# Reordering the last round of a fused attention and two-layer expert kernel, and one x piece a unit later

## The chip, the cores and the metric

The kernel runs on one core of a Trainium2 chip. The metric is the device time of one execution in microseconds (us). The core's engines are PE (TensorE, matmuls), DVE (VectorE), ACT (ScalarE), POOL (GpSimd) and SP (SyncE, which here issues the transfers). Each engine has its own queue of instructions and works it off in order; they meet through semaphores.

## The reference

```python
# windowed attention: 4 batches, 8 heads, 576 positions, 64 columns a head, window 64
attn = softmax(where(mask, q @ k.T / 8, -1e9)) @ v      # -> x [2304, 512]
# one dense layer pair
h = x @ w_in                                            # [2304, 2048]
x = where(h > 0, h, exp(min(h, 0)) - 1) @ w_out         # [2304, 512]
# 8 experts, weighted for each token by a balanced gate P (8 rounds of row and column scaling)
out = sum_e P[:, e:e+1] * (maximum(x @ w1[e], 0) @ w2[e])
```

## The kernel before, in words

**Attention** is done in 48 units of three 64-position blocks, in a software pipeline over n. In step n, PE makes the scores of unit n (L1307, L1314), the values of unit n - 4 (L1330) and turns the probabilities of unit n - 3 (L1340); ACT takes the exps of unit n - 1 (L757) and copies the turned probabilities of unit n - 3 out of PSUM (L766); POOL normalizes unit n - 2 (L584, `norm`); DVE does reductions and small sums (L981 to L1000). Between these, work for the next phase is laid in by tables. `ATT_X` says at which n a piece of x is prepared: `x_hi` on ACT (L743) rounds it, `x_lo` on DVE (L965) makes the remainder one step later, and SP's `store_x` (L476) writes it out in that later step. `ATT_X_SUMS` says at which n POOL makes the sums that some pieces need (`x_sum`, L623 to L637). For chunk 0 the piece (0, 6) and its sum (L637) stand at the same n = 36.

**The products** that follow run in 60 rounds (20 weight groups x 3 token chunks of 768). A round multiplies 2 x 2 blocks with seven products in place of eight (a fast matrix multiplication), up (x times w1, `up_step`) and down (times w2, `down_step`). Each product is 12 matmuls of 384 columns: every fp32 operand is split in a rounded part (`hi`) and a remainder (`lo`), and three of the four cross terms are made, for two PSUM banks and two halves of the depth. PE's stream in window w alternates: up step s of round w, then down step s of round w - 1. The last window (w = 60) has only the seven down products of round 59.

**What feeds a down product.** DVE turns the result of the up products into the activation in four quarters (`act_f`, L1083), and into four sums (`s3`, `s1`, `s2`, `s4`; L1015, L1019, L1025, L1031). Of each of the seven operands ACT makes the rounded part (`hi`, L809) and DVE the remainder (`lo`, L1008). After a down product DVE adds two PSUM banks into the accumulator `yacc` (`add_y`, L1103). The banks are used in turn, so a product waits for the `add_y` of the product two before it. Steps 0, 1 and 3 start their banks anew (`FRESH`); steps 2, 4, 5 and 6 add onto what the banks hold. Each `add_y` also waits for the one before it.

**The order around the change** is written out by hand: `IN_PLACE` for the order of `hi` and `lo`, and a list of calls for DVE in each window. At the end of window 59 DVE does `s3`, `s1`, `lo`, `act_f(59, 3)`, `s2`, `add_y(58, 6)`; in window 60 `lo`, `lo`, `s4`, `add_y(59, 0)`, `add_y(59, 1)`, and so on. SP then writes chunks 0 and 1 of the output whole (L550), and chunk 2 by quarters of 384 KB as they are complete (L555): H11 after step 1, H22 after step 4, H21 after step 5, H12 after step 6.

Of the kernel before, what the change touches and what calls it, by code (L numbers as in the profile page):

```python
# [8 lines left out]
ALU = mybir.AluOpType  # L9
# [13 lines left out]
STEPS = 7  # L23
FRESH = (0, 1, 3)

IN_PLACE = (0, 5, 1, 2, 3, 4, 6)

FIRST_REST = (0, 1, 5, 2, 3, 4, 6)


def build_program(nc, q, k, v, w_in, w_out, w_gate, w1, w2, out):
# [29 lines left out]
    CHUNKS = 3  # L61
# [78 lines left out]
    with ExitStack() as ctx:  # L140
# [3 lines left out]
        def sem(name):  # L144
            return ctx.enter_context(nc.semaphore(name))
# [88 lines left out]
        def staged_in(step):  # L234
# [2 lines left out]
            return [piece for n, piece in enumerate(STAGED[-STAGES:], len(STAGED) - STAGES)  # L237
                    if n % STAGES * 2 * QN < last and (n % STAGES + 1) * 2 * QN > first]

        def rests(r, step):  # L240

            return STEPS * r + (FIRST_REST if r == 0 else IN_PLACE).index(step) + 1

        def hq(r, quarter):
            return hb[:, r % 2, quarter, :]
# [86 lines left out]
        s_hi_done = sem("s_hi_done")  # L332
        s_lo_done = sem("s_lo_done")
        d_done = sem("d_done")
        y_read = sem("y_read")
        y_copied = sem("y_copied")

# [65 lines left out]
        for cc in POOL_SUMS:  # L403
            first = units_of(cc) + VALUE_LAG + 1

            for step, at in enumerate((0, 1, 4, 5, 6, 7, 9)):
                ATT_X[first + at] = (cc, step)
            for n, at in enumerate((0, 3, 4, 9)):
                ATT_X_SUMS[first + at] = (cc, n)
# [16 lines left out]
        def y_count(r, step):  # L426

            n = STEPS * r - len(COPY_STEPS) * len([i for i in COPIED if i < r])
            if r in COPIED:
                return n + len([i for i in range(step + 1) if i not in COPY_STEPS])  # L430
            return n + step + 1

        def wait_y(engine, r, step):

# [8 lines left out]
        def _(sp):  # L443
# [104 lines left out]
            for c1 in range(CHUNKS - 1):  # L548
                wait_y(sp, ROUNDS - CHUNKS + c1, 6)
                sp.dma_start(rows[:, :, c1 * CT:(c1 + 1) * CT], yacc[:, :, c1 * CT:(c1 + 1) * CT]).then_inc(stored, 16)  # L550
            for quarter, step in ((H11, 1), (H22, 4), (H21, 5), (H12, 6)):
                th, kh = quarter // 2, quarter % 2
                first = (CHUNKS - 1) * CT + th * HT
                wait_y(sp, ROUNDS - 1, step)
                sp.dma_start(rows[:, 2 * kh:2 * kh + 2, first:first + HT], yq(CHUNKS - 1, quarter)).then_inc(stored, 16)  # L555
            sp.wait_ge(stored, 16 * (CHUNKS + 3))

        @block.gpsimd
        def _(pool):
# [149 lines left out]
        def _(act):  # L709
# [85 lines left out]
                snap(r, 3, H22)  # L795

            def hi(r, p):
                step = IN_PLACE[p]
                if r >= 1:

                    act.wait_ge(d_done, STEPS * (r - 1) + step + 1)
                elif p == 0:

                    act.wait_ge(valued, UNITS)
                if p < 3:
                    wait_f(act, r, (1, 2, 4)[p])
                else:
                    act.wait_ge(s_added, 4 * r + (3, 1, 2, 4)[p - 3])
                nc.scalar.activation(ss[:, step, 0, :], hq(r, HOME[step]), ACT.Copy).then_inc(s_hi_done, 1)  # L809

            def elu_exp(r, i):
# [141 lines left out]
        def _(dve):  # L953
# [49 lines left out]
                    x_lo(*ATT_X[n - 1])  # L1003

            def lo(r, p):
                step = IN_PLACE[p]
                dve.wait_ge(s_hi_done, STEPS * r + p + 1)
                nc.vector.tensor_tensor(ss[:, step, 1, :], hq(r, HOME[step]), ss[:, step, 0, :].bitcast(F32),  # L1008
                                        ALU.subtract).then_inc(s_lo_done, 1)
# [75 lines left out]
            def add_y(r, step):  # L1085
                if r in COPIED and step in COPY_STEPS:
                    return
                c = r % CHUNKS
                acc = yq(c, (H11, H11, H21, H22, H22, H21, H12)[step])
                dve.wait_ge(d_done, STEPS * r + step + 1)  # L1090
                if r < CHUNKS and step in COPY_STEPS:
                    nc.vector.tensor_copy(acc, d_banks(r, step)).then_inc(y_read, 1)
                    return

                if r in COPIED:
                    wait_y(dve, r, {1: 0, 4: 3, 5: 2}[step])
                elif r - CHUNKS in COPIED and step == 6:
                    wait_y(dve, r - CHUNKS, 6)
                if y_count(r, step) > 1:
                    dve.wait_ge(y_read, y_count(r, step) - 1)  # L1100
                if SCALE_WINDOW <= r < SCALE_WINDOW + CHUNKS:
                    dve.wait_ge(y_scaled, r - SCALE_WINDOW + 1)
                nc.vector.tensor_tensor(acc, d_banks(r, step), acc, ALU.add).then_inc(y_read, 1)  # L1103
# [98 lines left out]
            for w in range(ROUNDS + 1):  # L1202
                r, before = w, w - 1
                up, down = w < ROUNDS, w >= 1
                if down:
                    lo(before, 2)
                if before == 0:
                    lo(before, 1)
                    s2(before)
                if down:  # L1210
                    lo(before, 3)
                    s4(before)
                gate_work(w, 0)
                if down:
                    add_y(before, 0)
                if up and w > 0:
                    add_c(r, 1, 1, H11)
                    turn_logits(w)
                if down:
                    add_y(before, 1)  # L1220
                if down:
                    lo(before, 4)
                x_piece(w, 0)
                if r < FF_ROUNDS and down:
                    lo(before, 5)
                if up:
                    act_f(r, 0)
                if r >= FF_ROUNDS:
                    lo(before, 5)
                x_piece(w, 1)  # L1230
                gate_work(w, 1)
                if up and w > 0:
                    lo(r, 0)
                gate_work(w, 2)
                if down:
                    add_y(before, 2)
                    lo(before, 6)
                x_piece(w, 2)
                gate_work(w, 3)
                if down:  # L1240
                    add_y(before, 3)
                if SCALE_WINDOW - 1 <= w < SCALE_WINDOW - 1 + CHUNKS:
                    scale_y(w - (SCALE_WINDOW - 1))
                if up:
                    add_c(r, 4, 3, H22)
                x_piece(w, 3)
                if w == 0:
                    lo(r, 0)
                gate_work(w, 4)
                if w == 0:  # L1250
                    add_c(r, 5, 3, H21)
                if up:
                    if r >= FF_ROUNDS:
                        act_f(r, 1)
                if down:
                    add_y(before, 4)
                if r < FF_ROUNDS:
                    act_f(r, 1)
                if w >= GATE_WINDOW:
                    x_piece(w, 4)  # L1260
                if up:
                    if w > 0:
                        add_c(r, 5, 3, H21)
                    if w < GATE_WINDOW:
                        x_piece(w, 4)
                    gate_work(w, 5)
                    if r >= FF_ROUNDS:
                        act_f(r, 2)
                if down:
                    add_y(before, 5)  # L1270
                if r < FF_ROUNDS:
                    act_f(r, 2)
                x_piece(w, 5)
                if w == 0:

                    s3(r)
                    act_f(r, 3)
                    s1(r)
                elif up:
                    s3(r)  # L1280
                    s1(r)
                    lo(r, 1)
                    act_f(r, 3)
                    s2(r)
                if down:
                    add_y(before, 6)
                gate_work(w, 6)
                x_piece(w, 6)

        @block.tensor  # L1290
        def _(pe):
# [48 lines left out]
                        last = nc.tensor.transpose(probt_ps(u)[:, i, :], prob[:, u % PROBS, i, :], ident[:])  # L1340
                    last.then_inc(prob_turned, 1)

            def product(banks, step, w_parts, place, x_parts, done, between=None):
                for j in range(2):
                    bank = banks[:, j, :]
                    for kt in range(2):
# [5 lines left out]
                        if j == 1 and kt == 0 and between is not None:  # L1352
# [3 lines left out]
                                         skip_group_check=True)  # L1356
                        last = nc.tensor.matmul(bank, w_parts[:, step, 1, cols], hi, start=False, stop=kt == 1,  # L1357
                                                skip_group_check=True)
                last.then_inc(done, 1)

            def up_step(r, step):
# [28 lines left out]
            def down_step(r, step):  # L1390
# [2 lines left out]
                if c == 0:  # L1393
                    pe.wait_ge(w_lo_done[1], STEPS * g + step + 1)

                if step >= 2:
                    wait_y(pe, r, step - 2)
                elif r > 0:
                    wait_y(pe, r - 1, step + STEPS - 2)
                else:  # L1400
                    pe.wait_ge(x1_done, UNITS)
                product(d_banks(r, step), step, w2t, step, ss, d_done, between=lambda: down_hop(r + 1, step))

            def hop(w, step):

# [65 lines left out]
            for w in range(ROUNDS + 1):  # L1471
                for step in range(STEPS):
# [4 lines left out]
                        up_step(w, step)  # L1477
                    if w >= 1:
                        down_hop_read(w, step)
                        down_step(w - 1, step)  # L1480


_INPUTS = ["q", "k", "v", "moe_w_in", "moe_w_out", "moe2_w_gate", "moe2_w1", "moe2_w2"]
# [24 lines left out]
```

## Time and profile before

| what | value |
|---|---|
| median of 3 runs | 1888.43 us (1887.8 to 1891.03) |
| the profiled execution | 1889.7 us; its span 1887.9 us |
| mean granted TensorE clock | 0.997 of full speed |
| PE busy | 1861.3 us (99%), 11640 matmuls |
| DVE busy | 1507.5 us (80%) |
| ACT busy | 836.6 us (44%) |
| POOL busy | 657.9 us (35%) |

The times of the rows are in us from the start of the span. A row of a timeline gives the start, the duration, the engine, the line, the operation, out<-in and the shape; in brackets stands the idle time before it and what ended it. Durations of pipelined instructions overlap a little, so the distance of two starts tells the pace. In an answer for one line the durations are in ns.

### The profile page before, as it was taken

The numbers are of one execution on the slowest core, as the hardware profiler recorded it, in microseconds if no ns is written. First come the engines' busy times: TensorE is split into PE (matmuls) and PEld (weight loads), VectorE is DVE, ScalarE is ACT, GpSimd is POOL, SyncE is SP. The second block draws the span as 40 slices with busy tenths as digits, with TensorE's granted clock in tenths as the row PEclk, the third lists the DMA queues.
The fourth block names the chain that finished last, engine by engine and source line by source line (L and its number), as shares of the span: only waits on it lengthen the run. The fifth ranks groups of instructions, "written<-read, shape, count | busy, mean of one in ns | idle before, by whom it ended". The sixth has DMA issues, their size and how long they took to land.

```text
span 1887.9 us, 31368 instructions
## 1 busy us (share of the span) xinstructions
PE 1861.3 (99%) x11640; PEld 1827.6 (97%) x11640; DVE 1507.5 (80%) x1834; ACT 836.6 (44%) x1401; POOL 657.9 (35%) x513
## 2 busy tenths in 40 slices
PE   8999999999999999999999999999999999999998
PEld 6688999999999999999999999999999999999998
DVE  5778777879998897877878878787788787787877
ACT  6876655656574524333334333343333333432422
POOL 6645233233433344233342433332323324233220
PEclk9999999999999999999999999999999999999999
DMA  9884766663557675666666666657666666666654
GB/s 254 289 319 158 249 213 208 218 231 115 206 191 250 236 254 197 243 226 208 219 226 216 211 226 225 224 206 245 217 222 215 222 224 208 226 227 210 215 189 151
DMA packets 96654, 414.75 MB, mean 220 GB/s; under 512 B 9576, under 2 KB 10744, under 8 KB 96504
## 3 DMA queue, kind: packets, MB, share of 16 engines
q1 hardware_dynamic: 96504, 412.74, 63.9%
q8 instruction: 95, 1.56, 0.3%
q14 instruction: 55, 0.45, 0.1%
HBM read 374.88 MB, written 37.82 MB: 219 GB/s over the span
## 4 chain that ended last, share of the span: by engine, by line
PE 91%; DVE 3%; issue 2%; DMA 1%; ACT 1%; POOL 1%; SPq 0%; DVEq 0%; ACTq 0%; POOLq 0%
PE ps L1350 30%; PE ps L1355 29%; PE ps L1357 29%; PE ps L1314 1%; PE ps L1330 1%; PE ps L1340 1%; DMA scratch<-k_dram 1%; DMA wraw<-moe_w_out_dram 1%; DVE xs L965 1%; DVE hb L1076 0%; DVE yacc L1103 0%; DVE ss L1008 0%; POOL scratch L584 0%; ACT ss L809 0%; PE ps L1307 0%
## 5 line engine op out<-in xcount | busy, mean ns | idle before, releaser
L809 ACT ACTIVATE ss<-hb 128x768 fp32r<-128x768 f32 x420 | 346.6, 843 | 696.3 <-DVE hb L1083 367.2
L1350 PE MATMUL ps<-xs,w1t 128*128 128x384 f32 x1680 | 563.3, 335 | 9.6 <-DVE xs L965 4.4
L1350 PE MATMUL ps<-ss,w2t 128*128 128x384 f32 x1680 | 562.2, 335 | 1.3 <-DVE ss L1008 1.0
L1355 PE MATMUL ps<-xs,w1t 128*128 128x384 f32 x1680 | 563.2, 335 | 0.0
L1357 PE MATMUL ps<-xs,w1t 128*128 128x384 f32 x1680 | 562.1, 335 | 0.0
L1355 PE MATMUL ps<-ss,w2t 128*128 128x384 f32 x1680 | 562.0, 335 | 0.0
L1357 PE MATMUL ps<-ss,w2t 128*128 128x384 f32 x1680 | 561.8, 334 | 0.0
L1103 DVE TENSOR_TENSOR yacc<-ps,yacc 128x768 f32<-128x768 f32 x396 | 377.6, 953 | 171.1 <-PE ps L1357 166.8
L1008 DVE TENSOR_TENSOR ss<-hb,ss 128x768 fp32r<-128x768 f32 x420 | 394.2, 954 | 17.1 <-ACT ss L809 12.2
L613 POOL TENSOR_TENSOR w1t<-wraw,w1t 128x512 fp32r<-128x512 f32 x140 | 188.9, 1362 | 476.9 <-DVE ss L1008 316.5
L613 POOL TENSOR_TENSOR w2t<-wraw,w2t 128x512 fp32r<-128x512 f32 x140 | 188.2, 1363 | 435.0 <-DVE hb L1031 226.4
L1350 PEld LDWEIGHTS ps<-xs,w1t 128*128 128x128 f32 x1680 | 315.6, 188 | 13.5 <-issue 7.1
L1350 PEld LDWEIGHTS ps<-ss,w2t 128*128 128x128 f32 x1680 | 316.1, 188 | 2.1 <-DVE ss L1008 1.3
L1355 PEld LDWEIGHTS ps<-ss,w2t 128*128 128x128 f32 x1680 | 316.0, 188 | 0.2 <-issue 0.2
L1355 PEld LDWEIGHTS ps<-xs,w1t 128*128 128x128 f32 x1680 | 315.6, 188 | 0.5
L1357 PEld LDWEIGHTS ps<-ss,w2t 128*128 128x128 f32 x1680 | 316.0, 188 | 0.0
L1357 PEld LDWEIGHTS ps<-xs,w1t 128*128 128x128 f32 x1680 | 315.9, 188 | 0.0
L971 DVE TENSOR_TENSOR hb<-ps,hb 128x768 f32<-128x768 f32 x180 | 172.1, 956 | 135.2 <-PE ps L1357 131.3
L747 ACT ACTIVATE hb<-ps 128x768 f32<-128x768 f32 x180 | 144.5, 803 | 77.3 <-PE ps L1357 75.6
L1083 DVE SCALAR_TENSOR_TENSOR hb<-hb,pb 128x768 f32<-128x768 f32 x126 | 141.0, 1119 | 2.9
L590 POOL TENSOR_TENSOR wraw<-wraw 128x512 f32<-128x512 f32 x40 | 53.2, 1331 | 192.1 <-DVE hb L1031 189.4
L722 ACT ACTIVATE w2t<-wraw 128x512 fp32r<-128x512 f32 x140 | 86.8, 621 | 70.8 <-PE ps L1357 70.8
(96 smaller groups left out, 1285.7 us busy)
## 6 DMA issues: line engine op xcount, KB each, us to landing
xs<-x_store SPq DMA_DIRECT2D x388, 768.0 KB, 4.3
wraw<-moe_w_dram SPq DMA_DIRECT2D x32, 1024.0 KB, 7.0
x_store<-xs SPq DMA_DIRECT2D x32, 768.0 KB, 4.6
pb<-p_store SPq DMA_DIRECT2D x24, 384.0 KB, 4.1
x_store<-w2t SPq DMA_DIRECT2D x10, 768.0 KB, 4.3
scratch<-q_dram SPq DMA_DIRECT2D x16, 288.0 KB, 5.1
scratch<-k_dram SPq DMA_DIRECT2D x16, 288.0 KB, 7.0
scratch<-v_dram SPq DMA_DIRECT2D x16, 288.0 KB, 7.4
```

The costliest lines, as they stand in the source:

```text
L590: nc.gpsimd.tensor_tensor(wtmp[i][:, 0], w_quarter(i, 0, 1), w_quarter(i, 0, 0), ALU.subtract) \
L613: nc.gpsimd.tensor_tensor(pair2(wt[i][:, step, 1, :]), w_operand(i, step), pair2(wt[i][:, step, 0, :].bitcast(F32)), ALU.subtract) \
L722: nc.scalar.activation(pair2(wt[i][:, step, 0, :]), w_operand(i, step), ACT.Copy) \
L747: nc.scalar.activation(pair2(hq(r, quarter)), c_banks(r, step), ACT.Copy).then_inc(c_snap, 1)
L809: nc.scalar.activation(ss[:, step, 0, :], hq(r, HOME[step]), ACT.Copy).then_inc(s_hi_done, 1)
L971: nc.vector.tensor_tensor(pair2(hq(r, quarter)), c_banks(r, step), pair2(hq(r, quarter)), ALU.add) \
L1008: nc.vector.tensor_tensor(ss[:, step, 1, :], hq(r, HOME[step]), ss[:, step, 0, :].bitcast(F32), ALU.subtract).then_inc(s_lo_done, 1)
L1083: nc.vector.scalar_tensor_tensor(h, src, 0.0, weight, ALU.max, ALU.mult).then_inc(f_done, 1)
L1103: nc.vector.tensor_tensor(acc, d_banks(r, step), acc, ALU.add).then_inc(y_read, 1)
L1350: nc.tensor.matmul(bank, w_parts[:, step, 0, cols], hi, start=step in FRESH and kt == 0, stop=False, skip_group_check=True)
L1355: nc.tensor.matmul(bank, w_parts[:, step, 0, cols], lo, start=False, stop=False, skip_group_check=True)
L1357: last = nc.tensor.matmul(bank, w_parts[:, step, 1, cols], hi, start=False, stop=kt == 1, skip_group_check=True)
```

## The change

Three things are done. In the last round the seven down products come in the order 0, 3, 2, 5, 4, 1, 6, the operands are prepared in the order 0, 5, 3, 2, 4, 1, 6, and DVE's list for the end of window 59 and for window 60 is written anew; SP writes the quarters in the order in which they are complete now (H21, H22, H11, H12). The last product signals after its first bank too; DVE adds the two banks of that product as two operations, and SP writes them as two transfers of 192 KB. In attention, the piece (0, 6) is prepared at n = 37 and not at n = 36; its sum stays at n = 36.

```diff
+LAST_DOWN = (0, 3, 2, 5, 4, 1, 6)
+LAST_PIECES = (0, 5, 3, 2, 4, 1, 6)
...
-            for step, at in enumerate((0, 1, 4, 5, 6, 7, 9)):
+            for step, at in enumerate((0, 1, 4, 5, 6, 7, 9 if cc else 10)):
                 ATT_X[first + at] = (cc, step)
...
-            for quarter, step in ((H11, 1), (H22, 4), (H21, 5), (H12, 6)):
+            for quarter, step in ((H21, 5), (H22, 4), (H11, 1)):
...
+            first = (CHUNKS - 1) * CT
+            sp.wait_ge(half_read, 1)
+            sp.dma_start(rows[:, 2, first:first + HT], yq(CHUNKS - 1, H12)[:, 0]).then_inc(stored, 16)
+            wait_y(sp, ROUNDS - 1, 6)
+            sp.dma_start(rows[:, 3, first:first + HT], yq(CHUNKS - 1, H12)[:, 1]).then_inc(stored, 16)
...
             def hi(r, p):
-                step = IN_PLACE[p]
+                step = pieces(r)[p]
...
-                if p < 3:
-                    wait_f(act, r, (1, 2, 4)[p])
+                if step in (0, 5, 1):
+                    wait_f(act, r, {0: 1, 5: 2, 1: 4}[step])
                 else:
-                    act.wait_ge(s_added, 4 * r + (3, 1, 2, 4)[p - 3])
+                    act.wait_ge(s_added, 4 * r + {3: 1, 4: 2, 2: 3, 6: 4}[step])
...
+                if r == ROUNDS - 1 and step == 6:
+                    dve.wait_ge(half_done, 1)
+                    dve.wait_ge(y_read, y_count(r, step) - 1)
+                    nc.vector.tensor_tensor(acc[:, 0], d_banks(r, step)[:, 0], acc[:, 0], ALU.add).then_inc(half_read, 1)
+                    dve.wait_ge(d_done, STEPS * r + STEPS)
+                    nc.vector.tensor_tensor(acc[:, 1], d_banks(r, step)[:, 1], acc[:, 1], ALU.add).then_inc(y_read, 1)
+                    return
+                dve.wait_ge(d_done, STEPS * r + down_order(r).index(step) + 1)
...
+                if before == ROUNDS - 1:
+                    add_y(before, 0)
+                    lo(before, 3)
+                    act_f(before, 3)
+                    add_y(before, 3)
+                    lo(before, 4)
+                    add_y(before, 2)
+                    lo(before, 5)
+                    s4(before)
+                    add_y(before, 5)
+                    lo(before, 6)
+                    add_y(before, 4)
+                    add_y(before, 1)
+                    add_y(before, 6)
+                    break
...
+                elif w == ROUNDS - 1:
+                    s3(r)
+                    s1(r)
+                    lo(r, 2)
+                    lo(r, 1)
+                    s2(r)
...
+                    if j == 0 and half is not None:
+                        last.then_inc(half, 1)
...
-                        down_step(w - 1, step)
+                        down_step(w - 1, down_order(w - 1)[step])
```

## Rows read from the trace of the kernel before

**Rows 1.** The page, busy time, share of the span and instructions of each engine

```profile
PE 1861.3 (99%) x11640; PEld 1827.6 (97%) x11640; DVE 1507.5 (80%) x1834; ACT 836.6 (44%) x1401; POOL 657.9 (35%) x513
```

**Rows 2.** Timeline of PE in the tail: start, duration, line, operation, idle before

```profile
1865.38 0.33 PE L1350 MATMUL ps<-ss,w2t 128*128 128x384 f32 x1
...
1867.46 0.33 PE L1350 MATMUL ps<-ss,w2t 128*128 128x384 f32 x1
...
1870.70 0.44 PE L1350 MATMUL ps<-ss,w2t 128*128 128x384 f32 x1 [1.00 <-DVE ss L1008]
...
1873.40 0.41 PE L1350 MATMUL ps<-ss,w2t 128*128 128x384 f32 x1 [0.34 <-DVE yacc L1103]
...
1883.70 0.34 PE L1357 MATMUL ps<-ss,w2t 128*128 128x384 f32 x1
```

**Rows 3.** Timeline of DVE in the tail

```profile
1864.37 0.95 DVE L1015 TENSOR_TENSOR hb<-hb 128x768 f32<-128x768 f32 x1
...
1868.83 0.95 DVE L1103 TENSOR_TENSOR yacc<-ps,yacc 128x768 f32<-128x768 f32 x1
1869.70 1.81 DVE L1008 TENSOR_TENSOR ss<-hb,ss 128x768 fp32r<-128x768 f32 x2
1871.43 0.95 DVE L1031 TENSOR_TENSOR hb<-hb 128x768 f32<-128x768 f32 x1
1872.30 2.01 DVE L1103 TENSOR_TENSOR yacc<-ps,yacc 128x768 f32<-128x768 f32 x2
...
1884.08 0.96 DVE L1103 TENSOR_TENSOR yacc<-ps,yacc 128x768 f32<-128x768 f32 x1 [1.13 <-PE ps L1357]
```

**Rows 4.** Timeline of ACT in the tail

```profile
1872.48 0.85 ACT L809 ACTIVATE ss<-hb 128x768 fp32r<-128x768 f32 x1 [1.15 <-DVE hb L1031]
```

**Rows 5.** The last transfer: SP's timeline, its landing, DMA in 40 slices of 1885 to 1887.9

```profile
1885.07 0.37 SPq L555 DMA_DIRECT2D out_dram<-yacc  x1
...
DMA to landing us min/median/max: 2.5/2.5/2.5
...
DMA  1000000000000499999999999997300000000000
```

**Rows 6.** Copies of 192 columns from PSUM on DVE, ns min/median/max

```profile
L1000 DVE COPY yacc<-ps x48: 329/348/358, 14.3 to 116.0; 128x192 f32<-128x192 f32 x48
```

**Rows 7.** Timeline of ACT in attention, n = 36

```profile
79.37 0.49 ACT L766 ACTIVATE scratch<-ps 128x384 f32<-128x384 f32 x1 [0.18 <-PE ps L1340]
81.82 0.84 ACT L743 ACTIVATE w2t<-yacc 128x768 fp32r<-128x768 f32 x1 [1.95 <-POOL yacc L637]
```

**Rows 8.** Timeline of POOL, n = 36 and 37

```profile
79.92 1.80 POOL L637 TENSOR_TENSOR yacc<-yacc,pb 128x768 f32<-128x768 f32 x1
81.69 0.82 POOL L584 TENSOR_TENSOR scratch<-scratch 128x384 f32<-128x384 f32 x1
```

**Rows 9.** Timeline of PE in attention: n = 38, 39, 40, 41 and 45

```profile
84.08 0.57 PE L1330 MATMUL ps<-scratch 128*64 128x64 f32 x12 [1.84 <-ACT scratch L766]
...
84.96 0.33 PE L1307 MATMUL ps<-scratch 128*128 128x384 bf16 x1
...
88.00 0.53 PE L1307 MATMUL ps<-scratch 128*128 128x384 bf16 x1
...
90.35 0.33 PE L1307 MATMUL ps<-scratch 128*128 128x384 bf16 x1
...
98.15 0.33 PE L1307 MATMUL ps<-scratch 128*128 128x384 bf16 x1
```

**Rows 10.** Windows: busy time by engine, granted clock (PEclk), DMA share, GB/s

```profile
86.40:90.00 3.60, 3.60 (x43) 2.66 (x41) 1.75 (x6) 1.67 (x9) 1.86 (x2) 0.65 1.02 369
1869.50:1870.70 1.20, 0.20 (x2) 0.00 (x0) 1.20 (x3) 1.20 (x3) 0.00 (x0) 1.00 0.00 0
```

**Rows 11.** The k loads issued from 60 to 110 us: issue in ns, landing

```profile
L450 SPq DMA_DIRECT2D scratch<-k_dram x4: 492/628/1194, 64.8 to 84.6; - x4
...
DMA to landing us min/median/max: 4.8/7.4/9.6
```

More of the change, by code:

```diff
@@ L238, in staged_in, with pieces, down_order @@
                     if n % STAGES * 2 * QN < last and (n % STAGES + 1) * 2 * QN > first]
+        def pieces(r):
+            return LAST_PIECES if r == ROUNDS - 1 else IN_PLACE
+        def down_order(r):
+            return LAST_DOWN if r == ROUNDS - 1 else tuple(range(STEPS))
         def rests(r, step):
-            return STEPS * r + (FIRST_REST if r == 0 else IN_PLACE).index(step) + 1
+            return STEPS * r + (FIRST_REST if r == 0 else pieces(r)).index(step) + 1
         def hq(r, quarter):
@@ L334, in build_program @@
         d_done = sem("d_done")
+        half_done = sem("half_done")
+        half_read = sem("half_read")
         y_read = sem("y_read")
@@ L430, in y_count @@
                 return n + len([i for i in range(step + 1) if i not in COPY_STEPS])
-            return n + step + 1
+            return n + down_order(r).index(step) + 1
         def wait_y(engine, r, step):
@@ L555, in _ @@
                 sp.dma_start(rows[:, 2 * kh:2 * kh + 2, first:first + HT], yq(CHUNKS - 1, quarter)).then_inc(stored, 16)
-            sp.wait_ge(stored, 16 * (CHUNKS + 3))
+            first = (CHUNKS - 1) * CT
[3 more added lines that the diff above has]
+            sp.dma_start(rows[:, 3, first:first + HT], yq(CHUNKS - 1, H12)[:, 1]).then_inc(stored, 16)
+            sp.wait_ge(stored, 16 * (CHUNKS + 4))
         @block.gpsimd
@@ L1005, in lo @@
             def lo(r, p):
-                step = IN_PLACE[p]
+                step = pieces(r)[p]
                 dve.wait_ge(s_hi_done, STEPS * r + p + 1)
@@ L1089, in add_y @@
                 acc = yq(c, (H11, H11, H21, H22, H22, H21, H12)[step])
-                dve.wait_ge(d_done, STEPS * r + step + 1)
+                if r == ROUNDS - 1 and step == 6:
[6 more added lines that the diff above has]
+                dve.wait_ge(d_done, STEPS * r + down_order(r).index(step) + 1)
                 if r < CHUNKS and step in COPY_STEPS:
@@ L1341, in attention, with product @@
                     last.then_inc(prob_turned, 1)
-            def product(banks, step, w_parts, place, x_parts, done, between=None):
+            def product(banks, step, w_parts, place, x_parts, done, between=None, half=None):
                 for j in range(2):
@@ L1394, in down_step @@
                     pe.wait_ge(w_lo_done[1], STEPS * g + step + 1)
-                if step >= 2:
-                    wait_y(pe, r, step - 2)
+                at = down_order(r).index(step)
+                if at >= 2:
+                    wait_y(pe, r, down_order(r)[at - 2])
                 elif r > 0:
-                    wait_y(pe, r - 1, step + STEPS - 2)
+                    wait_y(pe, r - 1, at + STEPS - 2)
                 else:
                     pe.wait_ge(x1_done, UNITS)
-                product(d_banks(r, step), step, w2t, step, ss, d_done, between=lambda: down_hop(r + 1, step))
+                product(d_banks(r, step), step, w2t, step, ss, d_done, between=lambda: down_hop(r + 1, step),
+                        half=half_done if r == ROUNDS - 1 and step == 6 else None)
             def hop(w, step):
```

## The prediction

> **What bounds the kernel now.** I read the page first: TensorE (PE) is busy 99% of the span [rows 1], so nothing that shortens another engine's work alone can matter. Only three things can: time in which PE stands idle, time in which it runs at the lower clock, and the stretch after its last matmul. The diff touches two places, so I read the timelines of all engines there: the last 25 us, and attention between 76 and 100 us, where the last x piece of chunk 0 is made.
>
> In the tail the reader is to see three holes. A product of 12 matmuls takes 2.08 us (1865.38 to 1867.46). The seven down products of the last round start at 1867.46, and the last matmul gives way at 1883.70 + 0.17 = 1883.87 [rows 2]: 16.41 us for 7 x 2.08 = 14.56 us of work, so 1.85 us are lost. The rows name the places: the second product (step 1) starts at 1870.70 where 1869.54 was possible (1.16 us), because it waits for VectorE's remainder (`lo`), which ends at 1869.70 + 0.95 = 1870.65 [rows 3]. The third (step 2) starts at 1873.40, about 0.5 us late, because `add_y(59, 0)` runs only at 1872.30. The first matmul after each hole is slow; that is the other 0.2 us. After the last product come the add (1884.08, 0.96 us), the issue at 1885.07, and a landing after 2.5 us [rows 3, 5]: 4.0 us from 1883.87 to the end of the span at 1887.9.
>
> In attention, PE waits 1.84 us before the value matmuls at 84.08 [rows 9]. Behind it: ScalarE (ACT) sat from 79.8 to 81.82 in front of the x piece (0, 6), waiting for GpSimd's (POOL) sum for that piece, 79.92 to 81.72 [rows 7, 8]. The exps and the copy that PE needs are queued behind it. After the hole the granted clock falls, with a mean of 0.65 between 86.4 and 90 [rows 10], a mix of the 1.2 and 2.4 GHz levels. Starts of a unit's first matmul (L1307) show its price: 84.96, 88.00, 90.35 [rows 9], so 5.39 us for two units, where the four units from 90.35 to 98.15 take 1.95 us each: 1.5 us lost.
>
> **The change part by part.**
>
> *The piece one unit later.* `x_hi(0, 6)` moves from n = 36 to 37. No instruction is added; the piece's `x_lo` and its store move to n = 38. ACT now does the exps of n = 37 at 79.8 (that input is ready), then copies the transposed probabilities as soon as PE has turned them (81.3), and has the copy done at 81.8. The value matmuls of n = 38 then start at 82.17 instead of 84.08. `x_hi` follows at 81.8, when POOL's sum ends at 81.72, so it waits for nothing. What is late next? POOL's norm at 81.69 + 0.83 [rows 8] is ready at 82.52, and PE turns that unit at 82.67: a margin of 0.15 us. `x_lo` lies on VectorE (DVE) at 83.3 behind a copy that waits for PE anyway. Going on so, unit by unit at 1.94 us, the first matmul of n = 39 comes at 83.05 instead of 84.96 (1.9 us earlier), and with no hole no loss of clock, so that of n = 41 comes at 86.93 instead of 90.35: 3.4 us. The store goes past one pair of q/k loads on SyncE's (SP) queue; its issue stays near 84, since the loads' wait ends at 82.3. The stage slot is next needed at n = 45, over 10 us on. Term: -1.9 us for the hole, -1.5 us for the clock. Bounds: if the same wait reappears at the next release, 0; at most the whole 3.4 us.
>
> *The order of the last round.* Removed ahead of the second product on DVE is only `act_f(59, 3)`; `lo` of step 3 takes its slot. Step 3 needs `s3`, done at 1864.37 + 0.95 = 1865.32 [rows 3]; ACT starts such a `hi` 0.1 us after its operand (1872.38 to 1872.48) [rows 3, 4], so the operand is ready at 1866.3 and `lo` costs DVE 0.1 us of waiting. Then the second product waits for `add_y(58, 6)`, now 1868.83 and then 1868.93 to 1869.88: start 1869.95 instead of 1870.70. `add_y(59, 0)` follows directly (1870.0 to 1870.95), not behind two `lo` and `s4`, so the third product starts without a hole at 1872.15. Walking on at 0.87 us a DVE operation: `lo` of step 2 is done at 1871.8; the fourth product (step 5) needs the add of step 3, done 1873.6 against 1874.2; the sixth (step 1) needs the add of step 5, done 1878.2 to 1878.4 against 1878.4; the seventh needs the add of step 4, done 1880.2 against 1880.5. So the margins are thin, 0 to 0.3 us in two places, but none breaks. A first matmul is slow once, not twice. PE's end: 1869.95 + 6 x 2.08 + 0.11 = 1882.54. Term: -1.3 us (bounds -0.8, if both thin margins break, and -1.85, all holes gone).
>
> *The last add by halves.* Half one needs six matmuls of the last product (1881.7) and `add_y(59, 1)` (1881.8): done at 1882.3, hidden. What remains after PE's end is the second half. No row has a 384-column add from PSUM; the copies of 192 columns take 0.35 us [rows 6] and the add of 768 takes 0.96 [rows 3]. It lies between; the straight line gives 0.55 us. Term: -0.4 us (bounds 0 and -0.6). The rows decide it, but one rule speaks against cutting operations up: the Trainium skill (VectorE: DVE Perf Modes, The TRN2 errata) gives an operation reading PSUM 120 cycles beside one per column, so halves pay the fixed part twice. By it the half costs (120 + 384) / 0.96 GHz = 0.53 us, an estimate, and the sum would hardly move.
>
> *The last transfer by halves.* The 384 KB transfer lands in 2.5 us, of which the engines are busy some 16 of 40 slices of 0.0725 us: 1.15 us; the rest is issue and completion [rows 5]. Half the bytes save half the busy part, 0.5 us, if the earlier ones are out of the way: H11 is issued at 1881.8 and moves for 1.15 us, half one at 1882.4, and the last at 1883.4. Term: -0.4 us (bounds 0, fixed time only, and -0.6). SP has one more issue of 0.37 us, over before the last add ends.
>
> Sum of the tail: 1.3 + 0.4 + 0.4 = -2.1 us; the span's end moves from 1887.9 to 1885.8. With attention: -5.5 us. Between the two places PE has its own work in every step, so a shift at 90 us should arrive at the end whole. The profiled execution took 1889.7 us (span 1887.9), so its counterpart is 1884.2. It lies 1.3 us above the median 1888.43, about one such loss of clock; taken from the median the sum would give 1882.9. I can't tell whether the median run holds the loss at 86 us, and take the middle: **1883.6 us**.
>
> **The rivals.**
>
> *The clock is not won (17%).* The hole of 1.84 us goes, but the 1.5 us of clock isn't in the median run, or is lost elsewhere. For: after the hole of 1.0 us at 1870 the granted clock stayed 1.00 [rows 10], so a hole doesn't always cost it, and the three runs lie 3.2 us apart. Against: the profiled run shows the loss plainly. Gain 4.0 us: 1884.4 from the median, 1885.7 from the profiled run; I take 1885.0. The Trainium skill (TensorE: Matmul & The Clock Gate, Part 1) says that the gate looks at activity with a phase of its own, so the same kernel differs from run to run; one trace can't show that.
>
> *The attention wait only moves (12%).* POOL's norm has a margin of 0.15 us, and loads have less time: a k load took up to 9.6 us (issued 84.6, landed 94.2) [rows 11] and is used at n = 45, now 98.15 [rows 9], then 94.7; issued at about 82.9 instead, it has 2.2 us to spare. If either is late by what was gained, the tail alone is left: 1886.3.
>
> *The tail gives half, or the halves don't overlap (7%).* A thin margin breaks twice, or the last transfer waits for the one before. Then -1.0 us in the tail: 1884.8.
>
> *Slower, through the loads (4%).* With the hole gone, transfers run into a queue already near full. The mechanism is one: from the point at which a q, k or v load lands over 2.2 us later than in the trace, PE waits at the pair's first unit; pairs 14 and 15 have three such loads, and a hole of the known size costs 1.84 + 1.5 = 3.35 us. Three of them: -5.5 + 10.05 = +4.6 us, 1893.0. Against: PE waited for no such load after the first few units of attention.
>
> **How the numbers follow.** The forecast, 60%: 1883.6, with a range of 1882.4 to 1884.8 from the two baselines. The rivals add 1885.0, 1884.8, 1886.3 and 1893.0. Leaving out the slower case and the outer part of the forecast's own spread gives 1881.5 to 1886.6. A measurement of this kernel can tell about 0.2% (3.8 us, 1884.65) from no change. Faster by more: nine tenths of 60%, half of 17%, some of 7%: 0.65. Slower: 0.04. Within: 0.31.
>
> **What would show it.** Right: no idle time of PE near 82 to 84 us, granted clock 1.00 from 84 to 90, ACT's `x_hi` after the copy of n = 37 without idle time; the second product 0.4 us after the first and no hole later; last add about 0.55 us, the last landing near 2.1 us. Wrong: a wait of PE on POOL's norm or on a k load between 82 and 100; PE's end later than 1883 less the shift; a last landing still at 2.5 us.

## The result

| | before | changed |
|---|---|---|
| median of 13 runs | 1888.43 us (1886.6 to 1892.73) | 1884.82 us (1881.18 to 1888.67) |
| the profiled execution | 1889.7 us, span 1887.9 us | 1884.82 us, span 1883.0 us |

The ratio is 0.9977, with a 95% interval of 0.9968 to 0.9986: 2.6 to 6.0 us faster with 4.3 in the middle, where 4.85 us was forecast. The two medians differ by 3.6 us, the two means by 4.3.

In the profile after, attention comes first. Timeline of PE, n = 37 to 41 (L1354 is the unit's first matmul, L1307 before; L1377 the value matmuls):

```profile
78.42 0.33 PE L1354 MATMUL ps<-scratch 128*128 128x384 bf16 x1
...
80.36 0.33 PE L1354 MATMUL ps<-scratch 128*128 128x384 bf16 x1
81.41 0.57 PE L1377 MATMUL ps<-scratch 128*64 128x64 f32 x12
82.30 0.33 PE L1354 MATMUL ps<-scratch 128*128 128x384 bf16 x1
...
84.24 0.33 PE L1354 MATMUL ps<-scratch 128*128 128x384 bf16 x1
...
86.18 0.33 PE L1354 MATMUL ps<-scratch 128*128 128x384 bf16 x1
```

The step is 1.94 us throughout; no bracket names a wait. The first matmul of n = 41 is at 86.18 where it was at 90.35 [rows 9]: 4.17 us, of which 0.75 us is an earlier start of this execution (POOL's sum runs at 79.16, before at 79.92 [rows 8]) and 3.42 us belongs to the hole and to the clock. The windows show the clock (PEclk is the third number from the right), and ACT's timeline the piece behind the copy of n = 37 with no idle time, as against [rows 7]:

```profile
82.00:86.00 4.00, 4.00 (x58) 2.99 (x59) 3.33 (x12) 3.67 (x20) 2.25 (x4) 1.00 1.05 419
86.00:90.00 4.00, 4.00 (x59) 2.99 (x58) 3.17 (x11) 3.62 (x13) 2.82 (x3) 1.00 1.03 289
```

```profile
80.56 0.49 ACT L783 ACTIVATE scratch<-ps 128x384 f32<-128x384 f32 x1 [0.44 <-PE ps L1387]
81.07 0.84 ACT L760 ACTIVATE w2t<-yacc 128x768 fp32r<-128x768 f32 x1
```

The tail, timelines of PE, DVE and SP, and the landing of the last transfer (L572):

```profile
1863.37 0.33 PE L1397 MATMUL ps<-ss,w2t 128*128 128x384 f32 x1
...
1865.91 0.41 PE L1397 MATMUL ps<-ss,w2t 128*128 128x384 f32 x1 [0.30 <-DVE yacc L1128]
...
1878.33 0.34 PE L1404 MATMUL ps<-ss,w2t 128*128 128x384 f32 x1
```

```profile
1876.62 0.96 DVE L1128 TENSOR_TENSOR yacc<-ps,yacc 128x768 f32<-128x768 f32 x1 [0.66 <-PE ps L1404]
1877.68 0.56 DVE L1111 TENSOR_TENSOR yacc<-ps,yacc 128x384 f32<-128x384 f32 x1
1878.70 0.56 DVE L1113 TENSOR_TENSOR yacc<-ps,yacc 128x384 f32<-128x384 f32 x1 [0.47 <-PE ps L1404]
```

```profile
1878.27 1.17 SPq L570 DMA_DIRECT2D out_dram<-yacc  x1
1879.48 0.43 SPq L572 DMA_DIRECT2D out_dram<-yacc  x1
...
DMA to landing us min/median/max: 3.2/3.2/3.2
```

From the start of the first down product to that of the last matmul it is 14.96 us, before 1883.70 - 1867.46 = 16.24 us [rows 2]: 1.28 us. One hole is left, the 0.3 us before the second product. The add that counts takes 0.56 us instead of 0.96. But the last transfer is issued 0.2 us after that add's end (1879.26), because SP still issued the half before it, and it lands (is complete) 3.2 us after its issue, where the whole quarter took 2.5 us [rows 5]. From the last matmul's start to the span's end it is 4.67 us, before 4.20. So in these two traces the tail as a whole gives only 0.8 us of the 2.1 expected. Together with 3.4 in attention and 0.75 at the start this is 5.0, against 4.9 us between the spans.

Two questions are left: why the transfer by halves didn't pay, and whether the median run wins the 1.5 us of clock that the profile shows.

### The profile page after: what moved, and what is told of

The parts are those of the page before. It is cut to its first block, busy times and chain, and to the rows that moved or that the text cites. A ratio compares the mean times of both kernels' runs of the same rounds, so it can differ in the third digit from the quotient of the medians.

```text
span 1883.0 us, 31370 instructions
## 1 busy us (share of the span) xinstructions
PE 1860.0 (99%) x11640; PEld 1826.9 (97%) x11640; DVE 1506.2 (80%) x1835; ACT 835.8 (44%) x1401; POOL 657.3 (35%) x513
## 4 chain that ended last, share of the span: by engine, by line
PE 93%; DVE 3%; issue 2%; ACT 1%; POOL 1%; DMA 0%; SPq 0%; DVEq 0%; ACTq 0%; POOLq 0%
PE ps L1397 30%; PE ps L1402 30%; PE ps L1404 30%; PE ps L1361 2%; PE ps L1387 1%; PE ps L1377 1%; DVE xs L982 1%; DVE hb L1093 0%; DVE ss L1025 0%; PE ps L1354 0%; DVE yacc L1128 0%; POOL scratch L601 0%; ACT ss L826 0%; DMA scratch<-k_dram 0%; PE ps L1468 0%
```

## Experiments

### The two parts alone

The moved piece alone, on the kernel before (`e_piece`):

```diff
-            for step, at in enumerate((0, 1, 4, 5, 6, 7, 9)):
+            for step, at in enumerate((0, 1, 4, 5, 6, 7, 9 if cc else 10)):
```

> The kernel before with one edit: the x piece (0, 6) at n = 37. Theory: the hole of 1.84 us and the loss of clock behind it go, 3.4 us at the first matmul of n = 41 and at the hole before n = 46, and the tail keeps its 4.0 us from PE's end to the span's end. Median 3.4 us below before. Rival (clock not won in an undisturbed median run): 1.9 us. Rival (wait only moves): 0, with a new hole of about 1.8 us between 82 and 100 us.

Measured: median 1885.74, ratio 0.9983 with a 95% interval of [0.9973, 0.9993] (brackets behind a ratio are this interval throughout), so 1.3 to 5.1 us with 3.2 in the middle. L1307 of n = 37 to 42 stand at 79.10, 81.04, 82.98, 84.92, 86.86 and 88.80, without a hole. The tail holds both old holes (1.00 and 0.34 us). The two forecasts of 3.4 and 1.9 us both lie in the interval; that the wait only moves is refuted.

The tail alone (`e_tail`), the changed kernel with that line put back:

```diff
-            for step, at in enumerate((0, 1, 4, 5, 6, 7, 9 if cc else 10)):
+            for step, at in enumerate((0, 1, 4, 5, 6, 7, 9)):
```

> The changed kernel with the piece (0, 6) back at n = 36: order, halves of add and transfer alone. Theory: from the start of the last round's first down product to PE's end 15.1 us (16.4 before), the last add 0.56 us, but the last landing 3.2 us after an issue that SP reaches 0.2 us late, so the tail in all gives 0.8 to 1.0 us. Rival (the landing was late by chance in the one profile): 2.1 us, with a last landing near 2.1 us after its issue.

Measured: median 1886.22, ratio 0.9986 [0.9975, 0.9997], 0.6 to 4.7 us, which holds both expected values. PE's part of the tail, from the first down product to the last matmul, is that of the changed kernel to 0.02 us. This trace has the hole in attention again, and it is the first to answer the second question. Timeline of PE, and the windows:

```profile
82.74 0.57 PE L1377 MATMUL ps<-scratch 128*64 128x64 f32 x12 [1.85 <-ACT scratch L783]
83.62 0.33 PE L1354 MATMUL ps<-scratch 128*128 128x384 bf16 x1
85.56 0.33 PE L1354 MATMUL ps<-scratch 128*128 128x384 bf16 x1
```

```profile
82.00:86.00 4.00, 3.26 (x48) 2.42 (x50) 2.93 (x12) 3.33 (x17) 1.66 (x2) 1.00 1.05 394
86.00:90.00 4.00, 4.00 (x62) 2.99 (x62) 2.63 (x10) 3.51 (x16) 3.38 (x3) 1.00 1.02 374
```

The same hole, 1.85 us, and the clock stays at its upper level; the next unit takes 1.94 us. The last transfer was issued at 1879.09, without a delay, and landed 2.7 us later: better than the 3.2 us of the first trace, but not the 2.1 us of the prediction. From the last matmul's start to the end it is 4.08 us, so this trace's tail gives 1.4 us against `before`.

### Both kernels again

No edit; a second trace of each (`e_same` the changed kernel, `e_before` the one before).

> The changed kernel once more, for a second trace. If the late landing of its last transfer (3.2 us in the first trace, 2.7 us with the same tail in the run without the moved piece) lies in the code, it is 2.7 to 3.2 us again; if it was chance, it can be 2.1 us, which the prediction had. SP's 1.17 us for the issue of the first half was chance if it is 0.4 us here.

> The kernel before once more, for a second trace. The hole of 1.8 us at n = 38 is there again; if the loss of clock behind it belongs to the hole, L1307 of n = 39 to n = 41 again takes 5.4 us; if it belongs to the single execution (the run with the tail alone had the hole and 3.9 us), either can come. Landing of the last transfer 2.4 to 2.9 us.

Measured: `e_same` 1882.94 us, span 1881.2. The issue of the first half takes 0.48 us, so 1.17 us was not a property of the code; the landing is 2.8 us, again over 2.5 us. `e_before` 1887.85 us, span 1886.1, with the hole and no loss of clock behind it:

```profile
82.50 0.57 PE L1330 MATMUL ps<-scratch 128*64 128x64 f32 x12 [1.84 <-ACT scratch L766]
83.38 0.33 PE L1307 MATMUL ps<-scratch 128*128 128x384 bf16 x1
85.32 0.33 PE L1307 MATMUL ps<-scratch 128*128 128x384 bf16 x1
```

Of the three traces with the hole of 1.84 us, one lost clock behind it. The stretch of 150 to 180 us, in which PE waits about 2.1 us for DVE's remainder of an x piece in all traces looked at, shows the same play in kernels that are equal there: a mean granted clock of 0.94 in `before` and in the first trace of the changed kernel, 1.00 in `e_same` and in `e_piece`:

```profile
150.00:180.00 30.00, 26.60 (x142) 25.66 (x140) 25.14 (x26) 20.80 (x30) 12.30 (x8) 0.94 0.50 167
```

```profile
150.00:180.00 30.00, 26.14 (x146) 24.89 (x145) 26.13 (x26) 20.10 (x29) 12.36 (x9) 1.00 0.54 173
```

The first is `before`, the second `e_same`. That the same code differs so agrees with the Trainium skill (TensorE: Matmul & The Clock Gate, Part 1), whose gate follows recent activity with a phase of its own; why it falls in one execution and not in another, these traces don't show.

The second question has a better answer than three traces. A loss has the same size each time: one that falls whole into a window of 5 us leaves a mean of 0.66 there, so it takes 0.34 x 5 = 1.7 us of full clock, 0.0009 of the mean over the span. Beside the one at 86 us, `before` has these two:

```profile
170.00:175.00 5.00, 5.00 (x22) 5.00 (x21) 4.18 (x4) 3.46 (x6) 3.58 (x3) 0.66 0.62 210
470.00:475.00 5.00, 5.00 (x20) 5.00 (x21) 4.97 (x6) 2.99 (x5) 2.43 (x1) 0.66 0.56 231
```

So the mean clock counts an execution's losses: three at 0.997 (`before`), two at 0.998 (`e_before` and the first trace of the changed kernel, at 165 and 465 us), one at 0.999 (`e_tail`), none at 1.000 (`e_same`, `e_piece`). Every execution has this mean on record, not only the profiled ones. In the 63 executions of the kernel before that are listed with it, in three series, it is 0.9976 on average, and none reaches 1.000; in the 13 of the changed kernel it is 0.9985, with two at 1.000, and in the 12 of `e_piece` 0.9988, with five at 1.000. That is about one loss fewer in an average execution of the changed kernel, where the forecast, by its middle between two baselines, had counted half of one. At the same mean clock the changed kernel's average lies 2.9 us (at 0.998, 6 executions against 27) and 3.5 us (at 0.999, 4 against 10) below that of before. Two limits: `e_tail`, with the hole, also has a little more clock (0.9981) than before, and the means don't tell at which of the three places a loss went.

### Is it ACT's wait for POOL's sum?

POOL's sum follows the piece to n = 37 (`e_sum_too`):

```diff
-            for n, at in enumerate((0, 3, 4, 9)):
+            for n, at in enumerate((0, 3, 4, 9 if cc else 10)):
```

> The changed kernel with POOL's sum for the piece (0, 6) moved to n = 37 too. If ScalarE's wait for that sum is the cause of the hole, it comes back one unit later (about 86 us if nothing else moves), 1.8 us long, and the kernel is 1.9 us slower than the changed one, 3.4 us if the clock falls behind the hole. If it was the place of the piece on DVE or SP, no hole comes back.

Measured: the hole comes back at n = 39, one unit later, with the same releaser, but it is 1.16 us long, not 1.84:

```profile
81.79 0.84 ACT L760 ACTIVATE w2t<-yacc 128x768 fp32r<-128x768 f32 x1 [1.28 <-POOL yacc L654]
```

```profile
84.05 0.57 PE L1377 MATMUL ps<-scratch 128*64 128x64 f32 x12 [1.16 <-ACT scratch L783]
```

The cause stands: ACT waits for POOL's sum, and PE's input is queued behind it. The expected price was too high, since ACT waits 1.28 us and not 1.95 here: POOL starts its sum 0.1 us after the first matmul of a unit on PE (79.88 against 79.81), where in `before` it was 0.75 us (79.92 against 79.17). Its time, median 1884.8, ratio 0.9979 [0.9969, 0.9989], can't be told from the changed kernel's: 1.2 us is below what the runs resolve.

### Where the last transfer's time goes

`e_one_transfer`, half adds and one transfer for H12:

```diff
-            sp.wait_ge(half_read, 1)
-            sp.dma_start(rows[:, 2, first:first + HT], yq(CHUNKS - 1, H12)[:, 0]).then_inc(stored, 16)
             wait_y(sp, ROUNDS - 1, 6)
-            sp.dma_start(rows[:, 3, first:first + HT], yq(CHUNKS - 1, H12)[:, 1]).then_inc(stored, 16)
-            sp.wait_ge(stored, 16 * (CHUNKS + 4))
+            sp.dma_start(rows[:, 2:4, first:first + HT], yq(CHUNKS - 1, H12)).then_inc(stored, 16)
+            sp.wait_ge(stored, 16 * (CHUNKS + 3))
```

> The changed kernel, H12 written by one transfer of 384 KB after the second half add. If two small transfers close behind each other are what lands late: issue of H11 and H12 0.37 us each, H12 issued within 0.1 us of the add's end, landing 2.5 us later, so the span from the last matmul to the end 3.5 us against 4.7 in the changed kernel: faster than it by 0.9 to 1.0 us. If the late landing has another cause (H11's transfer just ahead of it), the landing takes 3.2 us or more here too, and nothing is gained.

Measured: median 1883.51, ratio 0.9968 [0.9957, 0.9979]. Landing 2.4 us; from the last matmul to the end 3.83 us, 0.84 less than in the first trace of the changed kernel. By the times it is no slower than the changed kernel and may be faster; the intervals overlap. It leaves out the transfer by halves, the one part of the change for which the traces show no gain.

`e_order`, beside that the last add whole again (order and piece alone):

```diff
-                if r == ROUNDS - 1 and step == 6:
-                    dve.wait_ge(half_done, 1)
...
-                    return
```

> The changed kernel with the last add whole and the last transfer whole: order (and the piece) alone. Theory: PE's end as in the changed kernel; add 0.96 us, issue, landing 2.5 us: 4.0 us from the last product's end to the span's end, so 0.4 us slower than with half adds and one transfer, and 0.5 us faster than the changed kernel. Rival (half transfers pay): 0.8 us slower than the changed kernel.

Measured: median 1883.49, ratio 0.9978 [0.9966, 0.9991]; last add 0.96 us, landing 2.9 us, last matmul to end 4.72 us. The add behaves as expected; the landing is 0.4 us above the 2.5 us that I took as fixed. So one landing isn't a measure of another, not even for equal code. The times don't show the 0.4 us that the half adds should be worth: this median is that of `e_one_transfer` to 0.02 us, and so small a difference is below what they resolve.

`e_act_queue` issues the last half on ScalarE's queue, `e_act_first` the first half there and the last on SP's:

```diff
-            wait_y(sp, ROUNDS - 1, 6)
-            sp.dma_start(rows[:, 3, first:first + HT], yq(CHUNKS - 1, H12)[:, 1]).then_inc(stored, 16)
...
+            wait_y(act, ROUNDS - 1, 6)
+            act.dma_start(last, yq(CHUNKS - 1, H12)[:, 1]).then_inc(stored, 16)
```

```diff
-            sp.wait_ge(half_read, 1)
-            sp.dma_start(rows[:, 2, first:first + HT], yq(CHUNKS - 1, H12)[:, 0]).then_inc(stored, 16)
...
+            act.wait_ge(half_read, 1)
+            act.dma_start(first_half, yq(CHUNKS - 1, H12)[:, 0]).then_inc(stored, 16)
```

> The changed kernel, the last half (192 KB) issued on ScalarE's queue, which is idle then. If the small transfer lands late because SP's queue still has the one before it, issue follows the add by 0.1 us and the landing takes about 2.1 us: 0.6 to 1.3 us faster than the changed kernel. If half the bytes simply don't land sooner, the landing is 2.4 to 2.9 us.

> The changed kernel, the first half of H12 issued on ScalarE's queue, the last on SP's. If SP's queue held up the last issue, it follows the add within 0.1 us, and from its issue to the span's end 2.8 to 3.6 us pass, as for all others. Rival: a queue of its own for the half before it makes the last land at 2.1 us after issue.

Measured: issues within 0.1 us of the add's end in both, and landings of 3.3 and 3.4 us, as late as any. `e_act_queue`: median 1883.59, ratio 0.9973 [0.9963, 0.9983]; `e_act_first`, one execution: 1885.79 us. SP's queue isn't what holds the transfer up.

Last, the bytes themselves. `e_tiny_last` cuts the last transfer to 16 KB; `e_tiny_alone` leaves out the transfers of H11 and of the first half as well. Both leave part of the output unwritten, and each ran once:

```diff
-            sp.dma_start(rows[:, 3, first:first + HT], yq(CHUNKS - 1, H12)[:, 1]).then_inc(stored, 16)
+            sp.dma_start(rows[:, 3, first:first + 32], yq(CHUNKS - 1, H12)[:, 1, 0:32]).then_inc(stored, 16)
```

```diff
-            for quarter, step in ((H21, 5), (H22, 4), (H11, 1)):
+            for quarter, step in ((H21, 5), (H22, 4)):
...
-            sp.wait_ge(half_read, 1)
-            sp.dma_start(rows[:, 2, first:first + HT], yq(CHUNKS - 1, H12)[:, 0]).then_inc(stored, 16)
```

> The changed kernel, the last transfer cut from 192 KB to 16 KB (32 of 384 columns; the other columns of that block aren't written). If the bytes count in the landing, as the prediction had it, it comes at 1.6 to 1.9 us after the issue; if what is moved is hidden by a time of its own, 2.4 us or more, and 2.8 us or more to the span's end.

> As before, and the transfers of H11 and of the first half of H12 left out (those blocks aren't written), so that the 16 KB transfer stands alone for 3 us. If the transfers ahead of it delay its landing, it comes at 1.6 to 1.9 us here though it did not in the run with them; if it is fixed time, 2.4 us or more again.

Measured (the issue on SP, then its landing; first `e_tiny_last`, then `e_tiny_alone`):

```profile
1880.68 0.34 SPq L572 DMA_DIRECT2D out_dram<-yacc  x1
...
DMA to landing us min/median/max: 3.3/3.3/3.3
```

```profile
1880.45 0.34 SPq L570 DMA_DIRECT2D out_dram<-yacc  x1
...
DMA to landing us min/median/max: 1.4/1.4/1.4
```

A twelfth of the bytes lands no sooner than the 192 KB (3.3 us) with the two transfers ahead of it; alone it lands in 1.4 us. That looks as if what is in flight ahead decides, but the two traces differ in one thing more, which is told below. The traces side by side, in us (last matmul: from its start to the end of the span):

| last add, last transfer | landings | last matmul to end |
|---|---|---|
| whole, 384 KB (`before`, `e_before`, `e_piece`, `e_order`) | 2.5, 3.2, 2.7, 2.9 | 4.20, 5.03, 4.55, 4.72 |
| half, 384 KB (`e_one_transfer`, `e_sums_one`) | 2.4, 3.1 | 3.83, 4.53 |
| half, 192 KB (first trace, `e_same`, `e_tail`, `e_sum_too`) | 3.2, 2.8, 2.7, 3.3 | 4.67, 4.19, 4.08, 4.68 |
| half, 192 KB, ACT's queue used (`e_act_queue`, `e_act_first`) | 3.3, 3.4 | 4.66, 4.81 |

Means of the last column: 4.63, 4.18, 4.41. By them the half add saves its 0.4 us and the half transfer on top of it costs 0.2 us, but within a row the values lie up to 0.8 us apart. The busy share of the DMA engines shows what varies (40 slices of 0.1 us up to the span's end; first `e_one_transfer`, then the changed kernel's first trace):

```profile
DMA  0004999999999820000068989898989200000000
GB/s 15 31 15 169 384 399 384 384 415 369 353 369 384 307 62 15 31 31 15 31 230 323 430 338 399 338 415 323 415 338 338 62 0 0 0 0 0 0 0 0
```

```profile
DMA  9999941004999899999840000000000000000000
GB/s 384 369 369 353 353 154 46 31 15 154 399 338 415 323 400 354 384 353 399 323 154 31 15 31 15 31 31 15 31 15 31 31 0 0 0 0 0 0 0 0
```

From the last packet to the span's end it is 0.8 us in both. In the second, 1.1 us at 15 to 31 GB/s lie before that, about a sixteenth of the full rate, as if one of the 16 engines lagged; in the first there is none.

The traces say why one is late. A transfer is complete when 16 signals have come, one for each DMA engine, and a trace keeps the time of each. It also keeps single packets, and among them those of a queue that it names `instruction`: 95 in each trace, of 16 KB, each on one engine for 0.88 us or more. One of them falls into the tail of every trace, and takes 0.88 to 1.61 us there. In the view of the last 4 us of `e_tiny_last` it is this one, and nothing else moves in the nine empty slices behind the bytes of the other engines:

```profile
GB/s 399 338 415 338 399 323 415 323 415 307 292 140 108 178 0 0 0 0 0 0 0 0 0 3 5 3 0 0 0 0 0 0 0 0 0 0 0 0 0 0
...
q8 instruction: 1, 0.02, 1.6%
```

It runs from 1881.77 to 1882.79, and the last packets of the 16 KB transfer, of 128 bytes each, start at 1882.78. Set against the issue of the last transfer, in us:

| last transfer | end of the `instruction` packet | 15 signals by | the 16th |
|---|---|---|---|
| 384 KB: `before`, `e_one_transfer` | -1.8, -1.1 | 2.4, 2.4 | 2.5, 2.4 |
| 384 KB: `e_piece`, `e_order`, `e_sums_one`, `e_before` | 0.9, 1.1, 1.4, 1.4 | 2.4, 2.4, 2.5, 2.4 | 2.7, 2.9, 3.1, 3.2 |
| 192 KB: first trace, `e_same`, `e_tail` | -0.6, -0.9, -0.8 | 2.0, 1.9, 1.9 | 3.2, 2.8, 2.7 |
| 192 KB: `e_sum_too`, `e_act_queue`, `e_act_first` | 2.0, 2.0, 2.1 | 1.9, 1.9, 1.9 | 3.3, 3.3, 3.4 |
| 16 KB: `e_tiny_last` | 2.1 | 1.5 | 3.3 |
| 16 KB: `e_tiny_alone` | -0.7 | 1.4 | 1.4 |

Fifteen signals come at a time that the bytes set: 2.4, 1.9 and 1.4 us for 384, 192 and 16 KB, whatever is in flight ahead. So the half transfer does save its 0.5 us on fifteen engines. In rows two and four the sixteenth comes the later, the later the `instruction` packet ends. Where the packet ended before the issue, it depends on what follows. In `e_one_transfer` H11's sixteenth signal was 0.6 us late, but the engine had caught up when the last transfer began. The halves follow close behind each other, the engine passes its backlog on, and the last signal is still 0.8 to 1.1 us late. This also undoes the pair of 16 KB transfers: the packet ended 2.1 us after the issue in the one and 0.7 us before it in the other, so they don't show that the transfers ahead delay a landing. No run moved the packet, so this cause rests on fourteen traces that agree and not on an experiment. Why it comes when it does isn't known: in two traces of the kernel before it ended 1.8 us before the issue and 1.4 us after it.

### An attempt at more

`e_sums_one`: one transfer, and POOL's second and third sum a unit further apart, to take away the two holes of 1.0 us before L1340 and that of 0.74 us:

```diff
-            for step, at in enumerate((0, 1, 4, 5, 6, 7, 9 if cc else 10)):
+            for step, at in enumerate((0, 1, 4, 6, 7, 8, 10)):
...
-            for n, at in enumerate((0, 3, 4, 9)):
+            for n, at in enumerate((0, 3, 5, 9)):
```

> One transfer for H12 (with half adds), and in attention for both chunks the pieces at 0, 1, 4, 6, 7, 8, 10 and POOL's third sum one unit later, at 5. Theory: the two holes of 1.0 us before the turning of probabilities come from POOL doing its second and third sum in two units running, and that of 0.74 us from the ACT queue behind them; apart, they go, 2.0 to 2.7 us. With the transfer, 2.5 to 3.5 us faster than the changed kernel. Rival: POOL has no room anyway and the holes only move; then 0.5 to 1 us.

Measured: median 1888.79, ratio 1.0008 [0.9998, 1.0018]: the whole gain is lost, where 2.5 to 3.5 us more were expected. The holes only changed their place (0.80, 1.34, 0.79 and 0.58 us), and the later pieces of chunk 1 hold up the first weights, which lie in the same memory (`stage` in `w2t`): ACT waits for the store of a piece, and PE for ACT. From the waits of 100 to 160 us, and PE's timeline:

```profile
ACT w2t L737 <- DMA x_store<-w2t: 5.7, 2, 3.4
```

```profile
116.64 0.41 PE L1395 MATMUL ps<-xs,w1t 128*128 128x384 f32 x1 [2.85 <-ACT hb L762]
```

## Why the prediction was right, and where not

*The piece one unit later.* The step-by-step walk held: PE's value matmuls of n = 38 at 81.41, which is 82.16 on the clock of before, against 82.17; 1.94 us a unit from there; POOL's norm, with its margin of 0.15 us, was no bound; 3.42 us at n = 41 against 3.4. The loads had room enough. The term for the clock, -1.5 us, is right for the profiled execution but belongs to that one: of three traces with the hole one lost clock behind it. In a typical execution the changed kernel has about one loss fewer, by the mean clocks, so the clock is won there too, though not shown to be won at this place.

*The order.* -1.28 us against -1.3, with the second product the only one that waits (0.30 us). The thin margins held.

*The half add.* 0.56 us against 0.55 from the straight line between the copies [rows 6] and the whole add [rows 3]; the estimate of 0.53 was as near.

*The half transfer.* Here the step failed: "Half the bytes save half the busy part, 0.5 us, if the earlier ones are out of the way". The saving itself came true: fifteen of the 16 engines are done 1.9 to 2.0 us after the issue instead of 2.4, even a little before the 2.1 us forecast. But a transfer ends with its last engine, and the prediction, which went by the mean busy share of all 16, had no term for one engine that is late: 2.7 to 3.4 us in all six traces with halves. I had also taken 2.5 us as fixed, which was the luck of that trace: equal code gives 2.5 to 3.2. The bound that I gave, 0, is about what the traces show of the whole transfer.

*The sum.* The hole (1.9), the order (1.3) and the half add (0.4) make 3.6 us without any clock, against 2.9 and 3.5 at equal mean clock. One loss of clock fewer, at 1.5 us, makes it 5.1; measured were 2.6 to 6.0 with 4.3 in the middle, and the terms are no more exact than that. That 3.6 us is also the difference of the medians is chance, since these hold the clock as well. The forecast of 4.85 had the right mechanisms, but its total is in part luck: it counted 0.4 us for a transfer that gave nothing and only half of the one loss of clock. The median of 1884.82 lies nearer to the case "the clock is not won" (1885.0) than to the forecast, and the interval holds both; what speaks against that case is the mean clocks.

## What to carry to other kernels

When an engine waits in order for a slow producer, look at what is queued behind the wait: one unit's delay of a piece that nobody needed was worth more than the work on the tail, since PE's next input stood behind it. At a kernel's end, halving the last add shortens it by the 0.4 us expected. A transfer there is as late as its last engine: price it from several traces, look for packets of the queue `instruction` near it, and leave room between the last transfers, so that an engine that fell behind can catch up. And a loss of clock seen in one profile is to be priced with a chance, not in full; the mean clocks of all executions give that chance.

## What the runs showed of the hardware

A transfer of 16 KB was complete on fifteen of 16 engines after 1.4 to 1.5 us, one of 192 KB after 1.9 to 2.0 and one of 384 KB after 2.4 to 2.5, in all fourteen traces. The sixteenth engine was up to 1.8 us later, and the more so the later a 16 KB packet of the queue `instruction` ended, which took 0.88 to 1.61 us there. The issue of a 192 KB transfer took SP 0.34 us in most traces and 1.17 us in one. A hole of 1.84 us in PE's work was followed by a lower granted clock in one trace of three, and the hole of 2.1 us near 165 us in some and not in others. A loss took 1.7 us of full clock each time, and an execution had between none (a mean clock of 1.000) and three (0.997) in these traces.
